# One pooled token sum per round, local tile 4 scored between the two batches' pooled steps, and fewer TensorE fills

### What is the reference?

```python
# q, k, v: (2 batches, 8 heads, 576 tokens, 64); factor = 4
q_d = q.reshape(B, H, 144, 4, D).mean(axis=3)      # k_d, v_d likewise: four tokens pooled
out_up = repeat(softmax(scale * q_d @ k_d.T) @ v_d, 4, axis=2)
mask = abs(pos[:, None] - pos[None, :]) < 4        # a token sees 3 neighbours on each side
out_local = softmax(where(mask, scale * q @ k.T, -1e9)) @ v
x = (out_up + out_local) as (1152, 512)
# expert layer: expert_idx = argmax(x @ w_gate); relu(x_e @ w1[e]) @ w2[e], times the gate
# dense layer: h = x @ w_in;  (h * tanh(softplus(h))) @ w_out
```

### What was edited?

VectorE's sums over four tokens are spread: tile 0 before the rounds, then one tile in each of the rounds 0 to 7, where before rounds 2 and 6 had two. Local tile 4 moves from step 10 to step 7, between the pooled steps of the two batches; since its probabilities are then held until round 12, they get a place of their own in the buffer `raw`, whose fourth part is loaded with weights one tile later. The first pooled step of batch 1 becomes step 8. Fills stay in step 1 to 6 alone: those behind the transposes of tile 1 (14), those of step 0 (12) and those of the three pooled steps of batch 1 (3 times 16) go. GpSimd sets one more area to zero and fills one more area with the repeat pattern.

```diff
@@ -99,14 +99,15 @@
 
 
 
-STEPS = ([("local", t) for t in range(4)] + [("down", 0, 0, 0), ("down", 0, 0, 1), ("down", 0, 1, 0)]
-         + [("down", 1, 1, 0), ("down", 1, 0, 0), ("down", 1, 0, 1)] + [("local", t) for t in range(4, NT)])
+STEPS = ([("local", t) for t in range(4)] + [("down", 0, 0, 0), ("down", 0, 0, 1), ("down", 0, 1, 0), ("local", 4)]
+         + [("down", 1, 1, 0), ("down", 1, 0, 0), ("down", 1, 0, 1)] + [("local", t) for t in range(5, NT)])
 NS = len(STEPS)
 FIRST_DOWN = (STEPS.index(("down", 0, 0, 0)), STEPS.index(("down", 1, 1, 0)))
 
 
 LAG_X = 8
 HELD = NT // 2
+KEPT = HELD + 1
 ROUNDS = NT + LAG_X + 2
 
 
@@ -128,7 +129,7 @@
 assert sorted(ATT) == list(range(NS))
 
 
-POOLED_IN = {0: (0,), 1: (1,), 2: (2, 3), 3: (4,), 4: (5,), 5: (6,), 6: (7, 8)}
+POOLED_IN = {0: (1,), 1: (2,), 2: (3,), 3: (4,), 4: (5,), 5: (6,), 6: (7,), 7: (8,)}
 
 
 def build(nc, q, k, v, w_gate, w1, w2, w_in, w_out, consts, consts16, out, cap):
@@ -283,20 +284,29 @@
 
             return n + 2 if 0 <= n < NT - 2 else None
 
+        def kept(n):
+
+            return STEPS[n][0] == "local" and STEPS[n][1] < KEPT
+
+        def kept_probs(t):
+
+            unit, part = min(t, 3), t // 4
+            return raw[:, unit, part * H * P:(part + 1) * H * P]
+
         def prt(n):
 
-            if STEPS[n][0] == "local" and STEPS[n][1] < HELD:
-                return raw[:, STEPS[n][1], 0:H * P]
+            if kept(n):
+                return kept_probs(STEPS[n][1])
             return prT[:, prt_turn(n) % 2, :]
 
         def prt_turn(n):
 
-            return sum(not (STEPS[m][0] == "local" and STEPS[m][1] < HELD) for m in range(n))
+            return sum(not kept(m) for m in range(n))
 
         def prt_before(n):
 
-            same = [m for m in range(n) if not (STEPS[m][0] == "local" and STEPS[m][1] < HELD)]
-            return None if STEPS[n][0] == "local" and STEPS[n][1] < HELD or len(same) < 2 else same[-2]
+            same = [m for m in range(n) if not kept(m)]
+            return None if kept(n) or len(same) < 2 else same[-2]
 
         def x_turn(n):
 
@@ -450,7 +460,7 @@
                 sp.dma_start(raw[:, i, :].rearrange("p (k f) -> p k f", k=K1), expert_units(e)[i]).then_inc(s_raw[i], 16)
 
             for i in range(4):
-                sp.wait_ge(s_av, RANK[local_step(i)] + 1)
+                sp.wait_ge(s_av, RANK[local_step(i if i < 3 else KEPT - 1)] + 1)
                 load_unit(0, i)
             sp.wait_ge(s_scat, 16 * NT)
 
@@ -533,6 +543,8 @@
             pool.wait_ge(s_zero, 1)
             nc.gpsimd.memset(vwin[BLK:OD_ROWS, :, :], 0.0).then_inc(s_zero, 1)
             pool.wait_ge(s_zero, 2)
+            nc.gpsimd.memset(kept_probs(HELD)[BLK:OD_ROWS, :], 0.0).then_inc(s_zero, 1)
+            pool.wait_ge(s_zero, 3)
             nc.gpsimd.memset(x_sb[:, NT - 1, :], 0.0).then_inc(s_xz, 1)
             def sum_v(j):
 
@@ -566,15 +578,15 @@
 
             pool.wait_ge(s_cst, 16)
             pool.wait_ge(s_xz, 1)
-            for i in range(HELD):
-                rep_rows(raw[OD_ROWS:P, i, 0:H * P])
-            pool.wait_ge(s_rep, 2 * HELD)
+            for t in range(KEPT):
+                rep_rows(kept_probs(t)[OD_ROWS:P, :])
+            pool.wait_ge(s_rep, 2 * KEPT)
             for j in range(KH):
                 sum_v(j)
             pool.wait_ge(s_vd, KH)
             for i in range(2):
                 rep_rows(prT[OD_ROWS:P, i, :])
-            pool.wait_ge(s_rep, 2 * HELD + 4)
+            pool.wait_ge(s_rep, 2 * KEPT + 4)
             for j in range(KH, B * KH):
                 sum_v(j)
             pool.wait_ge(s_vd, B * KH)
@@ -965,8 +977,9 @@
                 need(gate)
                 V.tensor_scalar(x_sb[:, t, :], x_sb[:, t, :], r_gate[:, c], None, ALU.mult).then_inc(s_gx, 1)
 
-            for t in range(2):
-                q_copy(t)
+            q_copy(0)
+            pooled(0)
+            q_copy(1)
             for n in range(ROUNDS):
                 if 0 <= n - 1 < NS:
                     norm(n - 1)
@@ -1197,9 +1210,10 @@
                     t = STEPS[n][1]
                     if t == 0:
                         pe.wait_ge(s_vw[0], 16 * (BPB + 2))
-                        pe.wait_ge(s_rep, 2 * HELD + 4)
+                        pe.wait_ge(s_rep, 2 * KEPT + 4)
                     if t == NT // 2:
                         pe.wait_ge(s_vw[1], 16 * (BPB + 2))
+                        pe.wait_ge(s_zero, 3)
 
                     if t in OD_NEEDED:
                         pe.wait_ge(s_odv, od_placed(OD_NEEDED[t]))
@@ -1232,7 +1246,8 @@
             for t in range(2):
                 transpose_k(t)
                 transpose_q(t)
-                keep_warm(0, WARM_TILE)
+                if t == 0:
+                    keep_warm(0, WARM_TILE)
             pe.wait_ge(s_c16, 16)
             pe.wait_ge(s_edge, 1)
 
@@ -1263,10 +1278,12 @@
                         pe.wait_ge(s_exp, n - 1)
                     if n in FIRST_DOWN:
                         pe.wait_ge(s_qd, HELD + 1 if n == FIRST_DOWN[0] else NT)
+                    if turned(n - 1) == NT - 1:
+                        pe.wait_ge(s_qTc, NT)
                     if is_local(n):
                         pe.wait_ge(s_qTc, STEPS[n][1] + 1)
                         pe.wait_ge(s_kTc, min(STEPS[n][1] + 2, NT))
-                    if is_down(n) or STEPS[n][1] < HELD:
+                    if 0 < n < FIRST_DOWN[1] and not (is_local(n) and STEPS[n][1] >= HELD):
                         keep_warm(2 * (n % 2), WARM_DOWN if is_down(n) else WARM_LOCAL)
                     scores(n)
                 if turned(n) is not None:
```

### Where does the old version spend its time?

One profiled execution on the slowest core, in us unless ns is written; L12 is line 12 of the kernel. 1 busy time (PEld: TensorE's weight loads), 2 busy tenths in 40 slices (PEclk: granted clock), 3 DMA queues, 4 the chain that ended last, 5 costly groups with the idle time before them and its releaser, 6 DMA issues.

```text
span 472.4 us, 10279 instructions
## 1 busy us (share of the span) xinstructions
PE 449.5 (95%) x3520; PEld 416.4 (88%) x3521; DVE 275.4 (58%) x660; ACT 229.4 (49%) x629; POOL 134.9 (29%) x133
## 2 busy tenths in 40 slices
PE   9868999889999999999999999999999999999994
PEld 9758888778999999999999899889998899988982
DVE  5788368777102102101111699888888888888883
ACT  2657467831323333332233566566656565656541
POOL 9486434120000000000004356333352333433202
PEclk9979899988999999999999999999999999999999
DMA  9999999214678987985845223132141121321001
GB/s 186 191 183 162 168 384 370 81 67 160 244 238 306 375 287 268 360 288 221 303 156 198 65 73 74 18 104 74 44 157 44 63 70 45 104 97 44 1 0 67
DMA packets 72000, 74.85 MB, mean 158 GB/s; under 512 B 32800, under 2 KB 47776, under 8 KB 71968
## 3 DMA queue, kind: packets, MB, share of 16 engines
q1 hardware_dynamic: 70240, 69.71, 49.2%
q0 software_dynamic: 1728, 4.72, 2.6%
HBM read 64.98 MB, written 9.44 MB: 158 GB/s over the span
## 4 chain that ended last, share of the span: by engine, by line
PE 85%; DVE 7%; ACT 3%; issue 2%; DMA 1%; POOL 0%; POOLq 0%; SPq 0%; DVEq 0%; ACTq 0%
PE ps L1097 80%; ACT pr L663 2%; PE ps L1312 1%; PE ps L1173 1%; DVE qdT L840 1%; DMA xg<-x_by_expert 1%; DVE kdT L840 1%; PE ps L1218 1%; PE ps L1168 1%; DMA x_by_expert<-x_sb,xslot 1%; PE ps L1116 1%; DVE mx L881 0%; POOL out L618 0%; ACT prT L646 0%; DVE qT L854 0%
## 5 line engine op out<-in xcount | busy, mean ns | idle before, releaser
L597 POOL TENSOR_TENSOR wiL<-raw,wiH 128x512 fp32r<-128x512 f32 x48 | 62.4, 1303 | 254.8 <-ACT wiH L646 151.5
L1097 PE MATMUL ps<-xe,raw 128*128 128x128 f32 (+2 forms) x512 | 70.1, 298 | 1.6 <-issue 1.1
L1097 PEld LDWEIGHTS ps<-xe,raw 128*128 128x128 f32 x512 | 68.8, 191 | 2.3 <-issue 1.4
L1097 PE MATMUL ps<-hid,raw 128*128 128x128 f32 (+2 forms) x512 | 70.8, 297 | 0.0
L1097 PEld LDWEIGHTS ps<-hid,raw 128*128 128x128 f32 x512 | 69.0, 191 | 0.0
L1097 PE MATMUL ps<-x2L,wiH 128*128 128x384 f32 x192 | 65.3, 340 | 0.0
L1097 PE MATMUL ps<-x2H,wiH 128*128 128x384 f32 x192 | 65.1, 339 | 0.2 <-DVE x2L L1013 0.2
L1097 PE MATMUL ps<-x2H,wiL 128*128 128x384 f32 x192 | 64.6, 337 | 0.0
L1097 PE MATMUL ps<-woH,gH 128*128 (+1 forms) x144 | 56.9, 395 | 1.9 <-DVE gL L1013 1.9
L1013 DVE TENSOR_TENSOR woL<-wo_in,woH 128x1024 f32 x8 | 9.8, 1226 | 83.3 <-ACT woH L646 83.3
L1097 PE MATMUL ps<-woH,gL 128*128 (+1 forms) x144 | 57.2, 397 | 0.0
(11 more groups left out here) (130 smaller groups left out, 766.6 us busy)
## 6 DMA issues: line engine op xcount, KB each, us to landing
raw<-in_moe_w SPq DMA_DIRECT2D x32, 1024.0 KB, 6.8
raw<-in_moe_w_in SPq DMA_DIRECT2D x24, 512.0 KB, 3.7
x_by_expert<-x_sb SPq DMA_DIRECT2D x1, 4608.0 KB, 15.8
xg<-x_by_expert SPq DMA_DIRECT2D x8, 512.0 KB, 3.5
wo_in<-in_moe_w_out SPq DMA_DIRECT2D x8, 512.0 KB, 7.4
v<-in_v SPq DMA_DIRECT2D x4, 576.0 KB
qk_tok<-in_k SPq DMA_DIRECT2D x8, 256.0 KB, 4.6
qk_tok<-in_q SPq DMA_DIRECT2D x8, 256.0 KB, 5.1
```

Of the source, the lines that this page charges most:

```text
L597: nc.gpsimd.tensor_tensor(wiL[:, r, :, :], raw_wi_tile(r), wiH[:, r, :, :].bitcast(F32), ALU.subtract).then_inc(s_wil, 1)
L1097: return T.matmul(out_, a, b, start=start, stop=stop, skip_group_check=True)
```

### What were the times without the change?

| what | before |
|---|---|
| median of 3 runs | 469.91 us (468.69 to 471.36) |
| profiled execution: its own time, its span | 474.41 us, 472.4 us |
| busy of TensorE, VectorE, ScalarE, GpSimd | 449.5, 275.4, 229.4, 134.9 us |
| fills: matmuls in the whole program | 320, 14 to 50 in a place of the attention |
| attention rounds | about 7 to 105 us of the span |
| first matmul of the experts' transposes | 113.75 us |

### What did the forecast say?

TensorE's own work was taken as the path from 50 to 70 us. Pieces of 4.8, 1.64, perhaps 0.5, 0.8 and some 0.4 us sum to 8.1 us; less about 1.5 us, this gave 463.4 us (459.5 to 467.8).

### Faster or slower?

The edit cost 1.5% of the run time.

The change made the kernel slower: a median of 479.36 us (474.93 to 484.59, 10 runs) against 472.29 us (468.69 to 481.71, 10 runs), a ratio of 1.0149 with a 95% interval from 1.0101 to 1.0198. That is 7.0 us more (0.0149 of 472.29), where 6.5 us less than 469.91 us, the median of before known then, was forecast. Ratios compare a kernel's fast runs alone, and the profiled execution of after is a slow one: it took 485.07 us, with a span of 483.0 us, so that a part of the 10.6 us between the two spans is its own.

A forecast was written before the change was run, and what follows sets the result against it.

The forecast's parts named there:

- the stages behind the attention stay as they are: Stages after the attention's rounds, the experts included: claimed unchanged, so no time won or lost there.
- the dropped fills: TensorE in the attention: 16 fills in each of the last three pooled steps, 4.8 us; 26 at the start, 0.8 us.
- the spread token sums: VectorE's sums over tokens, before the first pooled step: spreading them claimed to win some 0.4 us.
- a filled wait: TensorE's wait for token sums at 47.6 us: local tile 4 fills it, 1.64 us and perhaps 0.5 us of slow clock.
- 1.5 us of the 8.1 us are lost again: Attention rounds: made shorter, they wait for v windows, placed pooled results and VectorE's routing, about 1.5 us off the gain.
- the strongest way to a slower kernel: Some five rounds from 45 us: without fills the clock falls, 12 us of work doubles, about 475 us; slower overall 0.05.

### Why was the prediction wrong?

The prediction was 463.4 us, 6.5 us less than before; the kernel became 1.49% slower (1.01 to 1.98%), about 7.0 us.

The main cause is code placement. The change takes 74 matmuls, each with its weight load, out of TensorE's program ahead of the experts' loop, which moves the loop's code within the 16 KB pieces in which the trace shows it being loaded. In the loop's first turn (with the start of the second) TensorE then stood still three times though the profile shows nothing that it waited for, 6.02 us in all against 0.84 us before, and the matmuls behind the longest wait ran at a mean clock of 0.84 instead of 1.00: this stretch took 38.56 instead of 31.36 us. In the 3.3 us around the longest wait the core's DMA moved two packets of instructions and nothing else, and TensorE went on 0.14 us after the larger one had landed. The kernel before, with its attention untouched and only the experts' code moved further in by 55 matmuls, took 39.88 us in this stretch and 2.09% more in all (1.46 to 2.72%). The change with the code moved back took 32.8 us there and 0.9991 of before (0.9936 to 1.0046), and with the code 127 matmuls nearer than in before 31.15 us and 1.0001 of before (0.9953 to 1.0049).

The steps of the prediction:

- That the stages behind the attention stay as they are. This is the step that failed. They compute the same with the same instructions, but with 74 fills fewer in front of them their code lies elsewhere, and the first turn of the experts' loop took 7.2 us more. The prediction counted fills as time on TensorE only, not as code.
- That the dropped fills, the spread token sums and a filled wait win 8.1 us in the attention. In the profiled execution TensorE did stand ready for the first product of a local tile with v at 49.4 us, where before it ran at 57.17 us, 7.8 us later. In part that was luck: between the first two pooled steps' fills lie 6.57 us in before, which ran the first 16 fills at the slower clock in 2.29 us, and 3.95 us in after, which ran them in 1.27 us, and four of the five later profiles of the same attention ran them in 2.29 us. And the wait of 1.64 us for token sums was not filled but moved: 0.56 us of it stayed, and 1.43 us of waiting for ScalarE's copy of the probabilities came behind it.
- That 1.5 us of the 8.1 us are lost again to waits for the windows of v (the pieces of v that the local tiles need), placed results and routing. The mechanism was right and the size depended on the execution: the first local product waited 4.5 us in the profiled one, and 2.35 us or nothing in later profiles of the same attention. From 53.8 to 66.8 us the profiled execution also had its clock at the slower level; an estimate of that from these 13 us at half speed is up to 6.5 us. With both, its experts started 3.4 us later than before's instead of 6.5 us earlier.
- What was waited for there is the load of the windows. The profile names GpSimd's copies of pooled results; with GpSimd's order changed so that the needed copies ended at 49.45 us, the product still began at 52.41 us. In three profiles with such a wait the last window landed 0.20 or 0.21 us ahead of the product, and with two other loads left out ahead of the windows there was no wait.
- That the strongest way to a slower kernel is a slower clock from 45 us on. The clock did fall in the profiled execution, but it doesn't explain the verdict: the same attention with the experts' code put back started its experts at 107.30 us in one profile and at 112.54 us in another, and the unchanged attention at 113.75 and 118.51 us. The forecast amounts to 107.25 us (113.75 - 6.5), met once; this stage moves by some 5 to 10 us from one execution to the next. With the code back, the whole is equal to before within 0.6%. Since the first turn there was still 1.46 us longer than before's, an estimate of what the attention gained is about 2 us (0.4 us + 1.46 us), give or take the 2.6 us of the interval. So how much of its gain remains on average stays open.

The Trainium skill's page "Runtime: NRT & Kernel Launch", in the section "Instruction fetch mechanics", says that code is fetched in 16 KiB blocks of 256 instructions, that crossing a boundary is mostly hidden, and that a taken branch to a block that isn't loaded forces a fetch and a stall. The runs agree with the block: counting the fills alone, code 254 instructions nearer than in before gave the old time, and 148 nearer or 110 further the long one. They fit the stall, at 3.23 us where the loop begins its second turn; "mostly hidden" doesn't hold here, with 6.02 us in one stretch. Which of the waits belong to taken branches, and why this place in a piece is bad, was not tried and is only argued.

### What carries over to other kernels?

Taking instructions out of a long unrolled program moves all code behind them, so after any change of the instruction count compare the first turn of each later loop in the two traces, and look for "issue" idle with instruction packets in it or just ahead of it in the DMA view. Before a small gain or loss is believed, time the kernel with the later code shifted by a part of a code piece, by writing out or rolling up some harmless repeated work; here that alone was worth 2%. And where TensorE is sped up towards a load, check first when that load lands: before the change the windows had landed at 51.39 us, 5.8 us ahead of the product that needs them, and after it at 53.68 us, 4.3 us behind the time at which TensorE was ready.

### What did the runs show of the hardware?

A place of code, not its amount, was worth 7 to 9 us in a stretch of 31 us. With the loop's code at its place in before or 127 matmuls (with their weight loads) nearer, the stretch took 31.36 and 31.15 us; with it 74 nearer or 55 further, it took 38.56 and 39.88 us.

Fills in very short turns were slow. In the kernel with turns of three fills, the weight loads were busy for only half the stretch, 5.99 of 12 us, where they were busy for 8.10 of 8.33 us during the same fills in before; windows of that kernel from 99 to 111 us:

```profile
99.00:111.00 12.00, 11.53 (x92) 5.99 (x88) 9.56 (x26) 0.00 (x0) 0.96 (x1) 0.87 0.38 131
```

90 fills took 12.29 us there, at a clock of 0.87, while 90 fills in turns of ten took 8.29 us in before, at 0.76; its experts started at 111.16 us though the last counts were nearly as early, at 98.79 us, as in the kernel that started them at 107.30 us, at 98.33 us.
